# Odd units' weight blocks in places of their own, splits spread over a step, plan normalisations spread over more steps

### What does this kernel compute?

```python
def _moe_ref(x, w_gate, w1, w2):            # x 2304 x 512, w1 8 x 512 x 1024, w2 8 x 1024 x 512
    logits = x @ w_gate
    P = np.exp(logits - logits.max())
    for _ in range(8):
        P /= P.sum(1, keepdims=True) + 1e-09
        P /= P.sum(0, keepdims=True) + 1e-09
        P *= N / E
    for e in range(E):
        h = np.maximum(x @ w1[e], 0.0)
        out += P[:, e:e + 1] * (h @ w2[e])

def _moe2_ref(x, w_gate, w_val, w_out, rms_g):   # w_gate, w_val 512 x 1536, w_out 1536 x 512
    xn = x / np.sqrt(np.mean(x * x, axis=-1, keepdims=True) + 1e-06) * rms_g
    g = xn @ w_gate
    return (g / (1.0 + np.exp(-g)) * (xn @ w_val)) @ w_out
```

### Which lines change?

The odd unit's first weights (from the second half on) are loaded into three places that nothing else uses at that time (`w1_top`, `w1_a21`, `w1_a22`), in place 4 of the half before; the load of `stage` moves behind the `x` blocks of place 5. The split of first weights goes from two spots of a step to three, that of the second weights from six pieces (five DVE operations in two spots of a step) to seven; the first sum of the second weights moves from place 0 to place 1, and their last sum is made in two operations. `plan_first` goes: its rows use a buffer of `plan_b`. The eight column sums of the plan are spread over steps 5 to 9, their uses over steps 5 to 10. In a DVE step, `gather` goes ahead of `low(s-1, 3)`; steps 0 and 1 do their splits in another order.

```diff
-WD_SPLITS = 6
-WD_COUNT = {O_A11: 1, O_S3: 2, O_A22: 3, O_S2: 4, O_S1: 5, O_S4: 5, O_A12: 6}
+WD_COUNT = {O_A11: 1, O_S3: 2, O_A22: 3, O_S2: 4, O_S1: 5, O_S4: 6, O_A12: 7}
+SINK_SUMS = [(5, 4), (5, 6), (6, 6), (7, 4), (7, 6), (8, 6), (9, 4), (9, 6)]
+SINK_TAKEN = [(5, 2), (6, 0), (7, 0), (7, 2), (8, 0), (9, 0), (9, 2), (10, 0)]
...
-    plan_t = at("plan_t", [P, 2, P], fp32, REST2 + 2 * H_SLOT)
-    plan_first = at("plan_first", [P, XW], fp32, X_HI2 + 4 * XW * 4)
+    plan_t = at("plan_t", [P, 2, P], fp32, HALF + 6 * WW * 4)
+    W1_TOP = HALF + 2 * NPROD * P * 4
+    w1_top = at("w1_top", [P, 2, WW], fp32, W1_TOP)
+    w1_a21 = at("w1_a21", [P, WW], fp32, REST1 + 2 * H_SLOT)
+    w1_a22 = at("w1_a22", [P, WW], fp32, REST2 + 2 * H_SLOT)
...
+        def load_w1_apart(u):
+            sp.wait_ge(w1_ready, NPROD * (u - 1))
+            row = [stream[stream_row(u, k)] for k in range(2)]
+            sp.dma_start(w1_top[:], row[0].rearrange("p (h n) -> p h n", h=2)).then_inc(w1_loaded[1], 16)
+            sp.dma_start(w1_a21[:], row[1][:, 0:WW]).then_inc(w1_loaded[1], 16)
+            sp.dma_start(w1_a22[:], row[1][:, WW:2 * WW]).then_inc(w1_loaded[1], 16)
...
             if s % 2 == 0:
...
+                if place == 4 and hf + 1 < HALVES:
+                    load_w1_apart(2 * hf + 3)
                 if place == 4 and hf + 1 < HALVES:
                     sp.wait_ge(prod_done, NPROD * s + O_A12 + 1)
                     load_w1(2 * hf + 2, 0)
...
-                if place == 5 and hf + 1 < HALVES:
-                    load_stage(hf + 1)
                 for o in range(NPROD):
                     sp.wait_ge(prod_done, NPROD * s + o + 1)
                     if d + 1 < DOUBLES:
                         load_x(d + 1, o)
...
-                    if place == 5 and hf + 1 < HALVES and o in (O_A12, O_A22):
-                        load_w1(2 * hf + 3, 0 if o == O_A12 else 1)
                 if place == 1 and hf:
                     load_a12(hf)
+                if place == 5 and hf + 1 < HALVES:
+                    load_stage(hf + 1)
...
# POOL step
             if place == 1:
-                if hf == 0:
-                    wd_sum(hf, O_S3)
-                wd_sum(hf, O_S1)
-                wd_sum(hf, O_S2)
+                for n in range(3):
+                    wd_sum(hf, n)
             if place == 2:
-                wd_sum(hf, O_S4)
+                for n in (3, 4):
+                    wd_sum(hf, n)
...
+            scale_first(s)
             scale(s, O_B22)
-            if place == 0 and s:
-                wd_sum(hf, O_S3)
-            scale_first(s)
...
# DVE: weights(s, k) and the step
-                for first, end in (((0, 2),), ((2, 5), (5, 7)))[k]:
+                last = ((5, 6), (6, 7)) if unit % 2 else ((5, 7),)
+                for first, end in ((), ((0, 2),), ((2, 5),), last)[k]:
                     w1_lows(unit, first, end)
-            if place == 0 and s and k == 1:
-                wd_low(hf, O_A11)
             if place == 1:
-                if k == 0 and hf == 0:
-                    wd_low(hf, O_A11)
-                wd_low(hf, (O_S3, O_A22)[k])
+                for o in ((), (O_A11, O_S3), (), (O_A22,))[k]:
+                    wd_low(hf, o)
             if place == 2:
-                for o in ((O_S2,), (O_S1, O_A12))[k]:
+                for o in ((), (O_S2,), (), (O_S1,))[k]:
                     wd_low(hf, o)
+            if place == 3:
+                for o in ((O_S4, O_A12), (), (), ())[k]:
+                    wd_low(hf, o)
...
             small_work(s, 0)
-            if d >= 0 and even:
-                gather(d, O_A11)
-            if s:
+            weights(s, 0)
+            if d >= 0:
+                gather(d, O_A11 if even else O_S1)
+            weights(s, 1)
+            if s > 1:
                 low(s - 1, 3)
-            if d >= 0 and not even:
-                gather(d, O_S1)
-            weights(s, 0)
...
+            weights(s, 2)
             keep_c12(s)
             small_work(s, 3)
             if d >= 0:
                 gather(d, O_S2 if even else O_S4)
+            add(s, 2)
...
             low(s, 0)
-            weights(s, 1)
+            weights(s, 3)
```

More of the change, by code:

```diff
@@ L90 @@
 H_PLACES = [O_B11, O_B21, O_B22, O_T3, O_T1, O_T2, O_T4]
-WD_SPLITS = 6
-WD_COUNT = {O_A11: 1, O_S3: 2, O_A22: 3, O_S2: 4, O_S1: 5, O_S4: 5, O_A12: 6}
-WD_SUMS = {O_S3: 1, O_S1: 2, O_S2: 3, O_S4: 4}
+WD_COUNT = {O_A11: 1, O_S3: 2, O_A22: 3, O_S2: 4, O_S1: 5, O_S4: 6, O_A12: 7}
+WD_SUMS = {O_S3: 1, O_S1: 2, O_S2: 3, O_S4: 5}
+WD_TURNED = 4
+SINK_SUMS = [(5, 4), (5, 6), (6, 6), (7, 4), (7, 6), (8, 6), (9, 4), (9, 6)]
+SINK_TAKEN = [(5, 2), (6, 0), (7, 0), (7, 2), (8, 0), (9, 0), (9, 2), (10, 0)]
 SPLIT_FIRST = 3
@@ L113 @@
     for n_half in range(2):
-        SCALE_FIRST[2 * (TP + 2 + n_pair) + n_half] = (n_pair, (2 * n_half, 2 * n_half + 1))
+        SCALE_FIRST[2 * (TP + 3 + n_pair) + n_half] = (n_pair, (2 * n_half, 2 * n_half + 1))
 OUTPUTS = []
@@ L224, in build @@
     h_split, h_raw = h_places("h_split", f32r), h_places("h_raw", fp32)
-    plan_t = at("plan_t", [P, 2, P], fp32, REST2 + 2 * H_SLOT)
     plan_b = at("plan_b", [P, 2, XW], fp32, X_HI2)
-    plan_first = at("plan_first", [P, XW], fp32, X_HI2 + 4 * XW * 4)
     HALF = X_HI2 + 2 * XW * 4
     stage = [at("stage0", [P, 2, 3, WW], fp32, ACC + acc_bytes // TP), at("stage1", [P, 2, 3, WW], fp32, HALF)]
-    assert HALF + 6 * WW * 4 <= X_HI2 + 4 * XW * 4
+    plan_t = at("plan_t", [P, 2, P], fp32, HALF + 6 * WW * 4)
[3 more added lines that the diff above has]
+    w1_a22 = at("w1_a22", [P, WW], fp32, REST2 + 2 * H_SLOT)
+    assert HALF + 6 * WW * 4 + 2 * P * 4 <= W1_TOP and W1_TOP + 2 * WW * 4 <= X_HI2 + 5 * H_SLOT
+    assert 2 * wa_bytes + 2 * H_SLOT + WW * 4 <= pair_bytes
     half_hi = at("half_hi", [P, NPROD, P], f32r, HALF)
@@ L507, in hidden_of, with w1_block, w1_there @@
         return v[:, :, 0, :], v[:, :, 1, :], w[:, :, 1, :]
+    def w1_block(u, o):
+        if u % 2 and u > 1:
+            return {O_A11: w1_top[:, 0, :], O_A12: w1_top[:, 1, :], O_S3: w1_a21[:], O_A22: w1_a22[:]}[o]
+        return w1_raw[u % 2][:, o, :]
+    def w1_there(u):
+        return 32 + 48 * (u // 2) if u % 2 else 32 * (u // 2 + 1)
     def staged(hf, j, o):
@@ L561, in load_w1 @@
                 .then_inc(w1_loaded[u % 2], 16)
+        def load_w1_apart(u):
[4 more added lines that the diff above has]
+            sp.dma_start(w1_a22[:], row[1][:, WW:2 * WW]).then_inc(w1_loaded[1], 16)
         def load_stage(hf):
             if hf:
-                sp.wait_ge(wd_ready, WD_SPLITS * (hf - 1) + WD_COUNT[O_S2])
+                sp.wait_ge(wd_ready, NPROD * (hf - 1) + WD_COUNT[O_S2])
+                sp.wait_ge(wd_summed, 5 * (hf - 1) + WD_TURNED)
             if hf > SPLIT_FIRST:
@@ L601, in load_half @@
             else:
-                sp.wait_ge(wd_ready, WD_SPLITS * (i // 2 + SPLIT_FIRST) + WD_COUNT[O_S2])
+                sp.wait_ge(wd_ready, NPROD * (i // 2 + SPLIT_FIRST) + WD_COUNT[O_S2])
+                sp.wait_ge(wd_summed, 5 * (i // 2 + SPLIT_FIRST) + WD_TURNED)
             if i == 0:
@@ L622, in load_plan @@
         def load_plan(d):
-            if d >= TP * 2 + 2:
+            if d < 3 * TP:
+                if d > 2 * TP:
+                    sp.wait_ge(acc_scaled, d - 2 * TP)
+            else:
                 sp.wait_ge(h_summed, NPROD * (2 * d - 3) + SUM_COUNT[O_B21])
+            if d == 3 * TP:
+                sp.wait_ge(acc_scaled, TP)
             sp.dma_start(plan_b[:, d % 2, :].rearrange("p (n t) -> p n t", t=P),
@@ L630, in load_plan_first @@
             if p:
-                sp.wait_ge(acc_scaled, p)
-            sp.dma_start(plan_first[:].rearrange("p (n t) -> p n t", t=P), plan_rows(0, p))\
+                sp.wait_ge(h_summed, NPROD * (2 * (2 * TP + p - 1) + 1) + SUM_COUNT[O_B21])
+            sp.dma_start(plan_b[:, (p + 1) % 2, :].rearrange("p (n t) -> p n t", t=P), plan_rows(0, p))\
                 .then_inc(plan_first_loaded, 16)
@@ L666, in _ @@
             hf, place, d = half_of_step(s), s % ROUND, s // 2
-            if s in (ROUND * 2, ROUND * 2 + 2):
-                load_plan_first((s - ROUND * 2) // 2 + 1)
+            if s in (4 * TP + 2, 4 * TP + 4):
+                load_plan_first((s - 4 * TP) // 2)
             if s % 2 == 0:
-                if 2 * TP <= d + 1 < DOUBLES:
+                if 3 * TP < d + 1 < DOUBLES:
                     load_plan(d + 1)
+                if place == 4 and hf + 1 < HALVES:
+                    load_w1_apart(2 * hf + 3)
                 if place == 4 and hf + 1 < HALVES:
@@ L697, in _ @@
                         keep_x_lo(TP - 1, o)
-                    if place == 5 and hf + 1 < HALVES and o in (O_A12, O_A22):
-                        load_w1(2 * hf + 3, 0 if o == O_A12 else 1)
                 if place == 1 and hf:
                     load_a12(hf)
+                if place == 5 and hf + 1 < HALVES:
+                    load_stage(hf + 1)
```

(141 more changed lines are left out.)

### What does the profiler show before the change?

How to read it: one execution, slowest core, us unless ns; L and a number is a source line. 1 busy time by engine, 2 the same in 40 slices (tenths; PEclk the granted TensorE clock), 3 DMA queues, 4 the chain that set the end, 5 groups by cost and what they waited for, 6 DMA issues and landing times.

```text
span 2234.5 us, 32530 instructions
## 1 busy us (share of the span) xinstructions
PE 2032.5 (91%) x11450; PEld 1926.1 (86%) x11451; DVE 1605.1 (72%) x2070; ACT 894.1 (40%) x1634; POOL 1223.2 (55%) x1062
## 2 busy tenths in 40 slices
PE   9989898999989898989899898989889889999999
PEld 7879797988889897988888898989888888989998
DVE  6646766686777777777767777777767587677666
ACT  5632233343434344444444444444434244434332
POOL 2865567776766676666667676767666430010000
PEclk9989899999999999999999999999999899999999
DMA  6675365657666666657566667567566234455453
GB/s 210 230 280 203 132 214 164 213 186 245 213 215 211 232 195 240 204 200 269 188 223 229 222 200 243 193 224 248 198 235 209 77 120 182 182 186 185 178 208 127
DMA packets 248431, 453.09 MB, mean 203 GB/s; under 512 B 19296, under 2 KB 129488, under 8 KB 248272
## 3 DMA queue, kind: packets, MB, share of 16 engines
q1 hardware_dynamic: 248272, 451.02, 59.2%
HBM read 407.62 MB, written 43.33 MB: 202 GB/s over the span
## 4 chain that ended last, share of the span: by engine, by line
PE 51%; POOL 12%; DVE 11%; DMA 11%; issue 7%; ACT 4%; SPq 3%; DVEq 0%; POOLq 0%; ACTq 0%
PE ps L1736 16%; PE ps L1738 16%; PE ps L1737 16%; DMA w_raw<-stream 6%; DMA kept_lo<-half_lo 3%; POOL w_raw L794 3%; POOL h_raw L845 3%; DVE h_split L1402 2%; POOL h_raw L835 2%; DVE acct L1365 2%; DVE w_lo L1281 1%; POOL x_raw L775 1%; ACT h_raw L1071 1%; DMA half_raw<-stream 1%; DVE half_lo L1298 1%
## 5 line engine op out<-in xcount | busy, mean ns | idle before, releaser
L1736 PE MATMUL ps<-x_hi,w_hi 128*128 128x384 f32 x1344 | 468.4, 349 | 107.7 <-ACT h_raw L1059 57.9
L1402 DVE TENSOR_TENSOR h_split<-h_raw,h_split 128x768 fp32r<-128x768 f32 (+1 forms) x384 | 418.5, 1090 | 164.6 <-ACT h_split L1077 113.3
L1736 PE MATMUL ps<-h_split,wd_hi 128*128 128x384 f32 x1344 | 460.5, 343 | 54.9 <-DVE acct L1365 44.9
L845 POOL TENSOR_TENSOR h_raw<-h_raw,h_raw 128x384 f32<-128x384 f32 x384 | 452.2, 1199 | 54.7 <-DVE h_raw L1392 28.9
L1738 PE MATMUL ps<-x_hi,w_lo 128*128 128x384 f32 x1344 | 456.0, 339 | 0.0
L1737 PE MATMUL ps<-x_lo,w_hi 128*128 128x384 f32 x1344 | 455.9, 339 | 0.0
L1738 PE MATMUL ps<-h_split,wd_lo 128*128 128x384 f32 x1344 | 455.7, 339 | 0.0
L1737 PE MATMUL ps<-h_split,wd_hi 128*128 128x384 f32 x1344 | 455.3, 339 | 0.0
L835 POOL TENSOR_TENSOR h_raw<-h_raw,plan_b 128x384 f32<-128x384 f32 x252 | 303.6, 1205 | 277.0 <-ACT h_raw L1071 234.4
L1077 ACT ACTIVATE h_split<-h_raw 128x768 fp32r<-128x768 f32 (+1 forms) x384 | 282.8, 761 | 356.0 <-POOL h_raw L845 341.1
L1736 PEld LDWEIGHTS ps<-x_hi,w_hi 128*128 128x128 f32 x1344 | 256.9, 191 | 143.0 <-ACT h_raw L1059 102.8
(11 more groups left out here) (163 smaller groups left out, 2919.0 us busy)
## 6 DMA issues: line engine op xcount, KB each, us to landing
x_hi<-kept_xh SPq DMA_DIRECT2D x329, 384.0 KB, 4.3
x_lo<-kept_xl SPq DMA_DIRECT2D x329, 384.0 KB, 5.5
w_raw<-stream SPq DMA_DIRECT2D x64, 256.0 KB, 7.1
plan_b<-kept_plan SPq DMA_DIRECT2D x42, 384.0 KB, 7.4
wb_hi<-kept_hi SPq DMA_DIRECT2D x18, 896.0 KB, 4.6
wb_lo<-kept_lo SPq DMA_DIRECT2D x18, 896.0 KB, 6.5
wa_hi<-kept_hi SPq DMA_DIRECT2D x17, 896.0 KB, 4.6
wa_lo<-kept_lo SPq DMA_DIRECT2D x17, 896.0 KB, 6.4
```

The lines of the kernel that those rows point to most:

```text
L845: nc.gpsimd.tensor_tensor(hidden(s, o)[2], hidden(s, a)[2], hidden(s, b)[2], ALU.subtract)\
L1402: nc.vector.tensor_tensor(lo, src, hi.bitcast(fp32), ALU.subtract).then_inc(h_ready[n], 1)
L1736: nc.tensor.matmul(out_ap, a_hi, b_hi, start=first, stop=False, **free)
```

### What were the times without the change?

| what | before |
|---|---|
| median of 3 runs (lowest, highest) | 2237.02 us (2230.06, 2244.36) |
| the profiled execution, its span | 2236.16 us, 2234.5 us |
| granted TensorE clock, mean | 0.978 of full |
| busy: PE, PE weight load, DVE | 2032.5 us, 1926.1 us, 1605.1 us |
| busy: ACT, POOL | 894.1 us, 1223.2 us |
| chain that ended last: PE, POOL, DVE, DMA, issue | 51%, 12%, 11%, 11%, 7% |
| chain, by line: `w_raw<-stream` (DMA), `w_raw` L794 (POOL) | 6%, 3% |

### What was expected?

TensorE was taken to set the pace, full except at changes of halves. About 75 us of idle time plus about 5 us from the normalisations made 80 us saved, giving 2157 us, range 2115 to 2215 us.

### Faster or slower?

The edit saved 3.6% of the run time.

| what | before | after |
|---|---|---|
| median of 3 runs | 2237.02 us | 2157.01 us (2153.76 to 2160.13) |
| ratio to before, 95% interval | | 0.9642 [0.9587, 0.9696] |
| span of the profiled execution | 2234.5 us | 2155.2 us |
| granted TensorE clock, mean | 0.978 | 0.984 |

What follows compares the result with a forecast made beforehand.

Steps and rivals of the forecast that it cites:

- The idle time lies at the changes of halves, about 9.4 us each, and half of it goes.: TensorE in the expert layer: about 141 us idle over 15 changes of halves; half taken as saved, about 75 us.
- POOL's wait of 6.0 us for the odd weights is the clearest cause.: At 12 changes of halves POOL idles 71.7 us for the odd unit's first weights, holding scalings and sums behind it.
- It goes because the odd weights are loaded a step earlier, into places of their own.: At changes of halves, loading the odd weights a step earlier should remove POOL's 6.0 us wait and free the x blocks.
- `stage` behind the x blocks may hold ACT and DVE by as much, 2252 us.: At 15 changes of halves, late second weights add about 1 us each; slower by over 1% was given 0.07.
- The gathers ahead of a split help.: In DVE's order, gathers come ahead of a split nobody needs soon; TensorE waited 38.5 us for gathers; no separate saving given.
- Splits that no longer stand in a lump help.: At changes of halves, splits no longer in one lump help; TensorE waited 18.4 us for weights' low parts; no separate saving.
- Spreading the normalisations is worth about 5 us.: Early on, it removes most of TensorE's 15.7 us wait for column sums, less latency moved elsewhere: about 5 us.
- The larger term: TensorE's idle time at changes of halves: half of it saved, about 5 us x 15 = 75 us.

### Why was the prediction right in its number and wrong in its main cause?

The main cause of the 80 us is the place of the `stage` load in the DMA list. Ahead of the x blocks of place 5, it held up everything behind it: SyncE waited in it 42.8 us at 12 changes of halves until a split half was stored, then came its own issues and transfer. Moving this load behind the x blocks, and nothing else, took the old kernel from 2237.46 to 2188.78 us, 49 us. With the load moved and only SyncE's wait left at its old spot it took 2208.59 us, so about 20 of the 49 us are the wait and the rest, by subtraction, the issues and the transfer. With this load and the odd weights' load both put back in the changed kernel, the time was 2230.72 us, against 2237.46 us for the kernel before: nearly all of the gain was gone, although every other part of the change was kept. The odd load alone put back gave 2167.32 us. The 30 us or so between the old kernel with `stage` moved and the changed kernel (2157.01 us) are not divided by the runs: about 10 go with the odd load's new place and time, the rest is DVE's new order, the splits and the first steps together.

Point by point:

- *The idle time lies at the changes of halves, about 9.4 us each, and half of it goes.* Right. TensorE idled 10.3 and 8.5 us at two of them before and 4.2 and 3.5 us after (4.1 for the second in an aligned window); from the fourth half on a half fell from 101.5 to 95.7 us on average, which over 12 halves is some 70 us. Forecast were 75 us, from 15 changes at 5 us each, and that half of the idle time would go was assumed, with no row behind it. Part of the 70 us, at most 12 by an estimate, is the clock: its seven spells at 1.2 GHz behind changes of halves, 24 us in all, are gone.
- *POOL's wait of 6.0 us for the odd weights is the clearest cause.* Right as a symptom: when `stage` alone was moved in the old kernel, POOL's wait fell from 71.7 to 16.7 us.
- *It goes because the odd weights are loaded a step earlier, into places of their own.* This is the step that failed. The prediction took the wait for a matter of where the odd load stood among the x blocks. With that load put back among them, and `stage` behind, POOL waited only 17.4 us and the kernel took about 10 us longer, with ratios to the kernel before whose intervals overlap ([0.9663, 0.9692], and [0.9587, 0.9696] for the changed kernel). The x blocks were late themselves: TensorE waited 19.0 us for them in the kernel before, and with `stage` moved alone no such wait is listed.
- *`stage` behind the x blocks may hold ACT and DVE by as much, 2252 us.* This was named as the danger and was the gain. At the change of halves looked at in the changed kernel, `stage` landed 8.1 to 9.6 us after issue, and its first reader, ACT at 1026.3 us, came 16 us after the first issue at 1010.1 us. What the prediction left out is SyncE's own waits, where the 42.8 us stood.
- *The gathers ahead of a split help.* In part. That swap alone made the old kernel 16 us faster (2220.98 us); undone in the changed kernel it made no clear difference (2160.74 us), since the time moved into waits for DVE's adds.
- *Splits that no longer stand in a lump help.* Not shown. With DVE's splits lumped again the changed kernel took 2145.91 us, no slower. Where these splits stand in DVE's list does count: with the weight splits behind the split of the hidden values again, and the gather of odd steps too, the changed kernel took 2200.61 us, with that gather alone put back 2160.74 us.
- *Spreading the normalisations is worth about 5 us.* Not contradicted, and not shown by itself. The traces say this much: TensorE's wait of 15.7 us for column sums is not listed after the change. The first load for a split half, in the fourth half, starts at 489.0 us before and 480.2 us after. With the loads of `stage` and of the odd weights both put back it starts at 484.3 us, so some 5 of these 9 us belong to the other parts of the change, the normalisations among them. No run took them by themselves.

The Trainium skill's page "DMA: Bandwidth & Descriptors" says in "Anatomy of one DMA — SWDGE (gpsimd) path" that a semaphore wait takes place on the sequencer that issues, not in the DMA engines. The trace agrees, though the loads here go out by SyncE and not by GpSimd: in the kernel before SyncE issued nothing from 1039.05 to 1042.73 us, and the x blocks behind the wait went out after it.

The larger term, 75 us of idle time, came out near its size with the wrong reason behind it: what was counted was TensorE's idle time, and much of that went whichever cause it had. That the forecast of 2157 us met the median of 2157.01 us is luck; the three runs alone lie between 2153.76 and 2160.13 us. Open: how the changed kernel does with `stage` ahead of the x blocks but the odd weights in their own places was not run, so whether the places of their own would have spared POOL without the move isn't known.

### What carries over to other kernels?

When a load comes late, read the waits of the queue that issues it before the load's own place: in a list worked off in order, one wait delays everything behind it, and here a transfer whose first reader came 16 us after its issue, about a step, stood ahead of the blocks that were needed next. Put the load with the longest wait and the latest use last. A row that names a wait tells who is held, not which edit helps; a run that moves one thing in the old kernel told more here than undoing one thing in the new one, where another part of the change stood in for it or a new wait arose.

### What did the runs show of the hardware that was not expected?

DVE's 384 splits of the hidden values took 1090 ns each on average before and 1224 ns after, with the same shapes and number, and its busy time rose from 1605.1 to 1649.3 us while the kernel became shorter. The two traces show what goes with it. A split of 128x768 beside which no POOL instruction ran took 0.95 us in both kernels (53 of 288 before, 57 after); those with POOL busy beside them nearly all the way took 1.27 us before (88) and 1.35 us after (102). On average POOL ran beside such a split for 0.74 us before and 0.85 us after. No run changed this alone, so that POOL is the cause is likely and not shown.

DMA came to 396 GB/s between 1048 and 1056 us in the kernel before, with the 16 engines counted as fully busy, so the transfers themselves may have held the late blocks there too, which would fit with 0.75 MB ahead of them counting beside the wait. A full DMA alone does not make blocks late: in the kernel after it came to 396 GB/s as well, from 1004 to 1012 us, and no wait of TensorE for x blocks is listed.
